# The slope's product of the second layer's leaky step, made by ScalarE instead of VectorE

## The edit

For each quarter of the second layer ScalarE makes relu(-h) in the scratch tile and then multiplies it in place by the slope, in two instructions; VectorE's join subtracts that from max(h, 0). On ScalarE the new function `below` stands right before the cast of the same quarter. VectorE's order is otherwise the same. In the diff, the four calls of `below` are shown with their neighbours cut.

```diff
@@ scalar engine
+            def below(k, n):
+
+                f = 2 * (k % PER) + QUARTERS[n][1]
+                act.wait_ge(summed, 7 * k + (1, 4, 5, 7)[n])
+                act.wait_ge(h_active, 4 * k + n)
+                act.activation(scratch[:, 2], hidden(k, n), ACT.Relu, scale=-1.0).then_inc(h_under, 1)
+                act.wait_ge(h_under, 4 * (k - PER) + n + 1)
+                act.activation(scratch[:, 2], scratch[:, 2], ACT.Copy, scale=alpha[:, f:f + 1]).then_inc(h_below, 1)
@@ scalar engine, for k in range(PER, NK)
                 if new:
                     factor_high(w, 4)
+                below(k, 0)
                 quarter_high(k, 0)
...
                 if last:
                     factor_high(w + 1, 3)
+                below(k, 1)
                 quarter_high(k, 1)
...
                 if w == 1:
                     for n in range(2):
                         split(NP + 2 * c + n)
+                below(k, 2)
                 quarter_high(k, 2)
...
                 if new:
                     rows_copied(w - 1, 4)
                     rows_copied(w - 1, 5)
+                below(k, 3)
                 quarter_high(k, 3)
@@ vector engine
             def leak(k, n):
 
-                f = 2 * (k % PER) + QUARTERS[n][1]
-                place, below = hidden(k, n), scratch[:, 2]
-                dve.wait_ge(summed, 7 * k + (1, 4, 5, 7)[n])
-                if k >= 1 or n >= 1:
-                    dve.wait_ge(h_active, 4 * k + n)
-                dve.tensor_scalar(below, place, 0.0, alpha[:, f:f + 1], ALU.min, ALU.mult).then_inc(h_below, 1)
+                place = hidden(k, n)
                 dve.wait_ge(h_below, 4 * (k - PER) + n + 1)
-                dve.scalar_tensor_tensor(out=place, in0=place, scalar=0.0, in1=below,
-                                         op0=ALU.max, op1=ALU.add).then_inc(h_active, 1)
+                dve.scalar_tensor_tensor(out=place, in0=place, scalar=0.0, in1=scratch[:, 2],
+                                         op0=ALU.max, op1=ALU.subtract).then_inc(h_active, 1)
```

More of the change, by code:

```diff
@@ L252, in build @@
         summed = sem("summed")
+        h_under = sem("h_under")
         h_below = sem("h_below")
```

## What the kernel has to compute

```python
def _moe2_ref(x, w_in, w_out, alpha):      # x 2304 x 512, w_in 512 x 2048, w_out 2048 x 512
    h = x @ w_in
    g = np.maximum(h, 0.0) + alpha * np.minimum(h, 0.0)
    return (g @ w_out).astype(np.float32)
```

## The kernel as it stood

| | before |
|---|---|
| time, median of 3 (us) | 843.94 (843.63 to 844.64) |
| span of the profiled execution (us) | 842.3 |
| PE busy | 836.0 us, 99% |
| DVE busy | 572.9 us, 68% |
| ACT busy | 339.4 us, 40% |
| chain that ended last | PE 98% |
| L1410 DVE, product with the slope, x96 | 40.2 us, 419 ns each |
| L1412 DVE, join, x96 | 53.7 us, 559 ns each |
| L1020 ACT, high part, x128 | 67.3 us, 526 ns each |
| busy from 600 to 700 us: PE, DVE, ACT | 100.00, 65.54, 18.57 us |

### One profiled run, no edit

How to read it: one execution, slowest core, us unless ns; L and a number is a source line. 1 busy time by engine, 2 the same in 40 slices (tenths; PEclk the granted TensorE clock), 3 DMA queues, 4 the chain that set the end, 5 groups by cost and what they waited for, 6 DMA issues and landing times.

```text
span 842.3 us, 14883 instructions
## 1 busy us (share of the span) xinstructions
PE 836.0 (99%) x5462; PEld 773.7 (92%) x5462; DVE 572.9 (68%) x1382; ACT 339.4 (40%) x841; POOL 133.6 (16%) x254
## 2 busy tenths in 40 slices
PE   8999999999999999999999999999999999999998
PEld 7999999999999999999999988888898898898887
DVE  7776676667667366667779676779665678665664
ACT  7666565565565354444445321224211123211111
POOL 6000000000000100522222222222222222222200
PEclk9999999999999999999999999999999999999999
DMA  6754368866454722989877865555845455654502
GB/s 233 268 158 144 112 210 300 287 222 222 157 170 151 233 93 75 298 252 284 254 213 229 250 201 146 142 144 138 248 117 123 115 119 145 161 125 100 127 12 75
DMA packets 81464, 148.58 MB, mean 176 GB/s; under 512 B 8432, under 2 KB 25584, under 8 KB 81392
## 3 DMA queue, kind: packets, MB, share of 16 engines
q1 hardware_dynamic: 49136, 88.89, 31.3%
q0 software_dynamic: 32256, 58.73, 27.8%
HBM read 107.23 MB, written 40.37 MB: 175 GB/s over the span
## 4 chain that ended last, share of the span: by engine, by line
PE 98%; DMA 1%; DVE 0%; SPq 0%; issue 0%; DVEq 0%; ACT 0%
PE hid L700 27%; PE hid L648 16%; PE acc L678 16%; PE acc L750 16%; PE acc L725 5%; PE bank_x L750 4%; PE bank_y L750 4%; PE bank_x L780 2%; PE bank_x L771 2%; PE bank_y L729 1%; PE bank_x L729 1%; DMA plain_mem<-in_v 1%; PE bank_x L835 1%; PE bank_y L835 1%; PE bank_x L700 0%; PE bank_y L700 0%
## 5 line engine op out<-in xcount | busy, mean ns | idle before, releaser
L700 PE MATMUL hid<-split_mem 128*128 128x384 f32 x1302 | 257.1, 335 | 0.0
L700 PEld LDWEIGHTS hid<-split_mem 128*128 128x128 f32 x1302 | 227.9, 188 | 15.5 <-issue 1.1
L623 POOL DMA_DIRECT2D split_mem<-factors_scratch x224 | 118.9, 535 | 657.2 <-PE hid L700 339.6
L1401 DVE TENSOR_TENSOR plain_mem<-hid,plain_mem 128x384 f32<-128x384 f32 x217 | 118.2, 554 | 109.4 <-PE hid L700 109.3
L1020 ACT ACTIVATE split_mem<-plain_mem 128x384 fp32r<-128x384 f32 x128 | 67.3, 526 | 279.9 <-DVE plain_mem L1412 278.9
L750 PE MATMUL acc<-w_out,split_mem 128*128 128x512 f32 x576 | 148.3, 393 | 0.0
L648 PE MATMUL hid<-split_mem 128*128 128x384 f32 (+2 forms) x780 | 147.2, 337 | 0.0
L678 PE MATMUL acc<-split_mem,w_out 128*128 128x384 f32 x768 | 145.1, 337 | 0.0
L648 PEld LDWEIGHTS hid<-split_mem 128*128 128x128 f32 x780 | 133.3, 188 | 2.5 <-issue 2.4
L678 PEld LDWEIGHTS acc<-split_mem,w_out 128*128 128x128 f32 x768 | 133.1, 188 | 1.2 <-issue 0.2
L750 PEld LDWEIGHTS acc<-w_out,split_mem 128*128 128x128 f32 x576 | 106.7, 188 | 16.9
(11 more groups left out here) (131 smaller groups left out, 839.3 us busy)
## 6 DMA issues: line engine op xcount, KB each, us to landing
split_mem<-factors_scratch POOLq DMA_DIRECT2D x224, 256.0 KB, 3.1
factors_scratch<-plain_mem SPq DMA_DIRECT2D x88, 256.0 KB, 3.1
plain_mem<-in_qk SPq DMA_DIRECT2D x15, 640.0 KB, 5.6
plain_mem<-in_v SPq DMA_DIRECT2D x18, 512.0 KB, 4.2
plain_mem<-in_w_in_a SPq DMA_DIRECT2D x24, 256.0 KB, 3.1
factors_scratch<-split_mem SPq DMA_DIRECT2D x24, 256.0 KB, 3.5
plain_mem<-x_scratch SPq DMA_DIRECT2D x8, 768.0 KB, 6.2
out<-plain_mem SPq DMA_DIRECT2D x17, 256.0 KB, 2.8
```

The lines of the kernel that those rows point to most:

```text
L623: pool.dma_start(ring[k % 2][:, n].rearrange("p w c -> p (w c)"), factors[(PER if w else 0) + c, PRODUCTS[n]]).then_inc(factor_cast[k % 2] ...
L700: mm = pe.matmul(product_bank(k, n)[:, 0:TILE], ring[k % 2][:, n, wi, cc * 128:(cc + 1) * 128], xc[n][:, xi, cc * TILE:(cc + 1) * TILE], s ...
L1401: dve.tensor_tensor(to, product_bank(k, made_by)[:, 0:TILE], of, ALU.add).then_inc(summed, 1)
```

## Measured

Run time went up by 1.9%.

The changed kernel takes 860.43 us (median of 4 runs, 859.11 to 860.72), the kernel before 843.98 us beside it (843.63 to 844.64). The ratio is 1.0189, 95% interval [1.0177, 1.0202]: 16.4 us slower. The direction was forecast; the size was 12 us, and the median lies 0.4 us above the upper end of the range.

The account below looks back on a forecast made before the run. The prediction took TensorE, nearly never idle, to set the second layer's pace. Its terms, 7 + 2.7 + 1 + 1.4, gave about 12 us on 843.9: 855.5 us, range 850 to 860.

Parts of the forecast that it names:

- VectorE's time is worth nothing, the two handoffs to TensorE count: Second layer: TensorE sets the pace; only lateness of a pair's last sum and ScalarE's copy of the next pair's first product counts.
- The two instructions take 1.2 us with their handoffs, against 0.45: Each quarter, second layer: ScalarE's two instructions, 0.62 us per column-operand operation, take 1.2 us with handoffs; VectorE's removed one 0.45 us.
- 1.0 us a pair behind the weight casts, seven pairs: First pass, second layer: product queues behind two weight casts; last sum about 0.7 us late, copy passes its load; 7 us.
- 2.7 us in the first pair of the first pass: Eighth pair of the first pass, its first: six row copies also stand in ScalarE's queue, costing 2.7 us.
- 1 us in the 16 pairs of the last two passes: Last two passes, no casts: copy moves about 0.7 us against 0.2 us of room or slightly none; 1 us in all.
- 1.4 us at the pass changes: Pass changes: row copies and wide factor casts stand ahead of the products on ScalarE, adding 1.4 us.

## Afterwards

### Why the prediction had the direction right and the pass changes too small

The main cause of the 16.4 us: the product takes 0.75 us longer on ScalarE, and where it stands in ScalarE's program order behind work for something else (weight casts, wide factor casts), it can't start early enough to make up for that. VectorE waits for the product in its own order, so the sums behind it come late, and TensorE, which was busy 99% of the time, waits for a sum or a copy. Place and length cost together: with the product at the same places but in one ScalarE instruction in place of two, the kernel took 845.7 us. With the product given back to VectorE in the eight pairs of the first pass alone, the kernel took 846.4 us; with ScalarE's product only in the 12 pairs that have nothing ahead of it, 844.5 us, the time of before; and with the third quarter's product moved ahead of the two weight casts and no instruction changed, 852.2 us.

Point by point:

- *VectorE's time is worth nothing, the two handoffs to TensorE count.* Right. VectorE's busy time fell from 572.9 to 533.6 us and nothing was gained. A further ScalarE instruction in the first quarter of 12 pairs cost nothing (844.3 us), and in the fourth quarter, ahead of the copy that TensorE waits for, 0.41 us a pair (848.7 us).
- *The two instructions take 1.2 us with their handoffs, against 0.45.* Right: 525 and 618 ns, and 1.20 us from the first one's start to the join's. The Trainium skill, page "ScalarE: Activation LUTs", section "Rules for kernel authors", would leave relu, min and multiplication to VectorE. The trace agrees for this shape in f32: one VectorE instruction of 419 ns against two of 525 and 618.
- *1.0 us a pair behind the weight casts, seven pairs: 0.7 by the late last sum and the rest by the late copy.* Right: 1.07 us in each of six pairs. The second product's matmuls came about 0.76 us late for the sum and the third product's another 0.23 us for the copy. The seventh pair is counted with the same 1.07. With the product in one instruction instead of two these six pairs lost nothing; they took 15.64 us, 0.13 less than before.
- *2.7 us in the first pair of the first pass, where six row copies also stand in ScalarE's queue.* It was 2.6, in a place that varies by 0.8 us by itself. With the third quarter's product ahead of the weight casts 1.2 us of it was left. What part the row copies have was not tested.
- *1 us in the 16 pairs of the last two passes, since the copy has 0.2 us of room or slightly none.* None in the ten that took 15.64 us both before and after. The copy ended 0.14 us ahead of its load, so the room was small and positive, and the added instruction in the fourth quarter showed its size: 0.53 us longer, 0.41 us lost.
- *1.4 us at the pass changes, with row copies and wide factor casts ahead of the products.* This is the step that failed. The pass changes cost 6.4 us: 2.8 us in the last pair of the first pass beyond its 1.07, 1.23 and 0.13 behind it, 1.66 in the last pair of the second, 0.58 behind that. The prediction gave this term no working. ScalarE's two wide casts delay the first quarter's product there, and VectorE has factor work of its own behind the join, in the same order, so a wait early in the pair doesn't end there. In the last pair of the first pass the first join started at 579.86 us; two wide low parts followed, then the second sum at 582.08, and the load that needs it stood idle for 0.61 us. The load behind the third sum stood idle for 0.41 us, and the one behind the seventh for 2.67. With one of the two wide casts moved behind the product and VectorE's wide low parts put around its join, on top of the product moved ahead of the weight casts, the kernel took 849.7 instead of 852.2 us.
- A part of that term that nobody had thought of: TensorE's long wait at the end of that pair (2.38 us) was followed by a stretch at half its clock, which made about 1.2 us more. The last part has its rows.

```profile
579.86 0.56 DVE L1421 SCALAR_TENSOR_TENSOR plain_mem<-plain_mem 128x384 f32<-128x384 f32 x1 [1.88 <-ACT plain_mem L1017]
...
580.34 1.82 DVE L1373 TENSOR_TENSOR split_mem<-plain_mem,split_mem 128x768 fp32r<-128x768 f32 x2
...
582.08 0.55 DVE L1415 TENSOR_TENSOR plain_mem<-hid,plain_mem 128x384 f32<-128x384 f32 x1
...
582.74 0.99 PEld L701 LDWEIGHTS hid<-split_mem 128*128 128x128 f32 x6 [0.61 <-issue]
...
585.41 0.99 PEld L701 LDWEIGHTS hid<-split_mem 128*128 128x128 f32 x6 [0.41 <-issue]
```

The forecast was 12 us, from 7, 2.7, 1 and 1.4; measured are 7.5, 2.6, 0 and 6.4. The three terms with a working came within 0.5 us or 1 us too large. The one put in without following the chain through a last pair was 5 us too small, and it took the median 0.4 us past the range's upper end of 860 us. Whether the time ends past 860 us is partly chance: of the four executions timed, the one whose mean clock was full took 859.1 us and the other three 860.3 to 860.7.

### What to carry to other kernels

Before work goes to an engine with idle time, read what stands ahead of it in that engine's program order, and follow the chain from its result to the next load of the engine that sets the pace: here 48 longer products were free, and 48 others of the same length cost 16 us. Shortening the product to one instruction gave back nearly all of that where it stood in the queue. Ask for the room in each kind of iteration, the first and last of a loop above all, since these carry the extra work; and when a piece of work is moved later, follow it to its own reader, as moving the low parts of two weight pieces took away a late load of 0.16 us and made the pairs 0.70 us longer. The Trainium skill, page "Perfetto Trace Analysis", section "Optimizing Scalar/DVE Operations", says that moving some work to ScalarE may make sense when VectorE is saturated. At 68% of the span, with the pace set by TensorE, it wasn't, and no run with the product on ScalarE was faster than the kernel before by more than the noise.

### What the hardware showed that I had not expected

TensorE's granted clock fell to its lower level behind one stall. Stretches of the kernel after (us; busy and count of PE, PEld, DVE, ACT, POOL; granted clock; DMA share, GB/s), and the matmuls there:

```profile
588.00:591.50 3.50, 3.50 (x19) 3.01 (x17) 2.20 (x5) 2.60 (x5) 0.53 (x1) 1.00 0.46 128
591.50:594.00 2.50, 0.12 (x2) 0.05 (x1) 2.33 (x5) 0.66 (x2) 0.53 (x1) 1.00 0.45 120
594.00:595.50 1.50, 1.50 (x7) 1.50 (x8) 0.43 (x1) 1.01 (x2) 0.00 (x0) 0.73 0.08 25
595.50:596.50 1.00, 1.00 (x4) 0.81 (x3) 0.41 (x2) 0.83 (x3) 0.53 (x1) 0.50 0.00 0
596.50:598.00 1.50, 1.50 (x5) 1.13 (x5) 0.75 (x2) 1.47 (x4) 0.00 (x0) 0.50 0.55 101
598.00:600.00 2.00, 2.00 (x11) 1.84 (x10) 1.51 (x3) 1.37 (x3) 0.45 (x1) 0.97 0.18 55
```

```profile
593.98 1.66 PE L701 MATMUL hid<-split_mem 128*128 128x384 f32 x6 [2.38 <-DVE plain_mem L1415]
595.43 2.77 PE L751 MATMUL bank_x<-w_out,split_mem 128*128 128x512 f32 x6
```

TensorE was busy up to 591.6 us, stood idle 2.38 us, and went on at full clock until about 594.6; then the grant was 0.50, which is 1.2 GHz of 2.4, until about 598. Six matmuls of a row group took 2.77 us there, and 1.55 us elsewhere. After the idle stretch of 1.82 us in pair 8 of the same execution the clock stayed at 1.00:

```profile
473.70 1.28 PE L701 MATMUL hid<-split_mem 128*128 128x384 f32 x6 [1.82 <-DVE plain_mem L1415]
...
473.70:476.00 2.30, 2.30 (x12) 2.06 (x12) 0.61 (x2) 1.64 (x4) 0.53 (x1) 1.00 0.77 225
```

So it did in the run with the product ahead of the weight casts, where the wait at the end of pair 15 was 1.45 us:

```profile
586.97 1.30 PE L701 MATMUL hid<-split_mem 128*128 128x384 f32 x6 [1.45 <-DVE plain_mem L1415]
588.11 1.56 PE L751 MATMUL bank_x<-w_out,split_mem 128*128 128x512 f32 x6
...
587.00:588.50 1.50, 1.50 (x8) 1.45 (x9) 0.43 (x1) 1.00 (x2) 0.00 (x0) 1.00 0.56 175
588.50:590.00 1.50, 1.46 (x8) 0.92 (x7) 0.91 (x3) 1.34 (x3) 0.53 (x1) 1.00 0.16 26
```

That run also tells what the slow stretch cost. Pair 16 lost 0.31 us there at full clock, since the copy was late, and 1.23 us in the kernel after: 0.9 us of it goes to the clock. The product behind the stall took 1.14 us up to the first row group (586.97 to 588.11) and 1.45 us in the kernel after (593.98 to 595.43): another 0.3 us, which the table counts under pair 15. Together that is about 1.2 us.

The stretch seems not to come every time. The kernel after was timed in four executions. Three have a mean granted clock of 0.998 and took 860.3 to 860.7 us; the fourth has 1.000 and took 859.1 us. Only one of the first three was read in its timeline, so that the others lost their clock at the same place is likely and not shown.

The Trainium skill, page "TensorE: Matmul & The Clock Gate", section "What's actually happening", says that the array's clock is gated by how busy it has lately been, and knows two levels, full and half. The trace agrees with both. That one such stretch can follow a single wait in a kernel that is otherwise 98% busy was new to me. What sets it off wasn't tested: no run kept the clock up through the same wait.
